# Chunked delta-rule attention on one core: solving values and keys apart and passing the state through U, in place of a step matrix per chunk

**Profile.** The page is one execution under the profiler, slowest core; times in us unless marked ns, Lnnn a source line. Parts: engine busy times, 40 slices in busy tenths (PEclk is TensorE's granted clock), DMA queues, the critical chain, the costliest instruction groups (busy, mean ns, idle before and its releaser), DMA issues. The chain is left out here.

```text
span 448.9 us, 13196 instructions
## 1 busy us (share of the span) xinstructions
PE 389.1 (87%) x5551; PEld 368.1 (82%) x5552; DVE 306.5 (68%) x566; ACT 221.7 (49%) x393; POOL 67.9 (15%) x76
## 2 busy tenths in 40 slices
PE   3296888899999799999899962699999998999991
PEld 3295878779998689999878962599999998999991
DVE  6999797978777769944326337785776876646650
ACT  3337332567622236631216734284695674547640
POOL 3101100000200000010000011713243243311211
PEclk9999999999999899999989995599999999999997
DMA  7995003297000383110330039527458468180000
GB/s 154 334 265 100 3 3 74 65 187 261 30 30 4 80 174 101 38 37 6 74 72 1 18 92 394 180 53 276 159 199 310 124 228 315 29 298 21 24 3 25
DMA packets 27876, 54.34 MB, mean 121 GB/s; under 512 B 4468, under 2 KB 21424, under 8 KB 27344
## 3 DMA queue, kind: packets, MB, share of 16 engines
q1 hardware_dynamic: 23648, 48.04, 35.8%
q0 software_dynamic: 3136, 4.73, 3.4%
q10 hardware_dynamic: 1040, 0.79, 0.8%
HBM read 44.30 MB, written 9.44 MB: 120 GB/s over the span
## 5 line engine op out<-in xcount | busy, mean ns | idle before, releaser
L1400 PE MATMUL PS<-xTh,w1h 128*128 128x224 f32 (+1 forms) x192 | 55.8, 291 | 3.7 <-DVE xTl L1308 1.8
L1401 PE MATMUL PS<-xTl,w1h 128*128 128x224 f32 (+1 forms) x192 | 55.1, 287 | 0.0
L1402 PE MATMUL PS<-xTh,w1l 128*128 128x224 f32 (+1 forms) x192 | 55.1, 287 | 0.0
L1011 PE MATMUL PS<-w_in_h,mlpT 128*128 128x512 f32 x144 | 48.9, 414 | 1.3 <-ACT GX L367 1.0
L1400 PE MATMUL PS<-w2h,hTh 128*128 128x384 f32 x136 | 46.1, 339 | 0.0
L1402 PE MATMUL PS<-w2h,hTl 128*128 128x384 f32 x136 | 45.5, 335 | 0.0
L1401 PE MATMUL PS<-w2l,hTh 128*128 128x384 f32 x136 | 45.5, 334 | 0.0
L1314 DVE SCALAR_TENSOR_TENSOR hTl<-PS,hTh 128x384 fp32r<-128x384 f32 x64 | 35.4, 553 | 12.1 <-ACT hTh L1174 11.6
L1400 PEld LDWEIGHTS PS<-xTh,w1h 128*128 128x128 f32 x192 | 37.7, 197 | 5.2 <-issue 2.3
L1174 ACT ACTIVATE hTh<-PS 128x384 fp32r<-128x384 f32 x64 | 31.7, 496 | 17.9 <-PE PS L1402 12.0
L1343 POOL DMA_INDIRECT out<-yo,oiu x24 | 24.3, 1010 | 96.8 <-ACT yo L1185 84.6
(11 more groups left out here) (180 smaller groups left out, 890.3 us busy)
## 6 DMA issues: line engine op xcount, KB each, us to landing
w1r<-w SPq DMA_DIRECT2D x8, 1536.0 KB, 6.5
w2r<-w SPq DMA_DIRECT2D x8, 1536.0 KB
KP<-kv SPq DMA_DIRECT2D x3, 1536.0 KB, 12.8
mlpT<-yT SPq DMA_DIRECT2D x12, 288.0 KB, 4.2
QT<-qt SPq DMA_DIRECT2D x6, 384.0 KB, 6.2
out<-zero SPq DMA_DIRECT2D x12, 192.0 KB, 4.1
x<-rowst SPq DMA_DIRECT2D x12, 192.0 KB, 1.9
XE<-w_out_t SPq DMA_DIRECT2D x1, 1536.0 KB, 6.5
```

What stands on the lines that cost most here:

```text
L1011: last = pe.matmul(PS[:, h_bank(n) + s, :], mlpT[:, n, x, c, :], w[:, c, o], start=(c == 0 and j == 0), stop=(c == KD - 1 and j == 2))
L1400: pe.matmul(out_ap, lhs[0], rhs[0], start=first, stop=False)
L1401: pe.matmul(out_ap, lhs[0], rhs[1], start=False, stop=False)
L1402: return pe.matmul(out_ap, lhs[1], rhs[0], start=False, stop=final)
```

**Starting point.**

| what | value |
|---|---|
| time, 3 runs | median 453.74 us (450.33 to 453.87) |
| profiled execution | 450.68 us, span 448.9 us |
| PE busy | 389.1 us (87%), 5551 instructions |
| DVE busy | 306.5 us (68%), 566 instructions |
| ACT busy | 221.7 us (49%), 393 instructions |
| POOL busy | 67.9 us (15%) |

**Task.**

```python
def _attn_ref(q, k, v, beta):                 # 2 batches, 8 heads, 768 tokens, 48 wide
    k_n = k / (norm(k) + 1e-06)
    state = zeros((B, H, D, D))
    for t in range(S):
        kt, vt, bt = k_n[:, :, t], v[:, :, t], beta[:, :, t, None]
        y[:, :, t] = einsum('bhd,bhde->bhe', q[:, :, t], state)
        v_old = einsum('bhde,bhd->bhe', state, kt)
        state = state + bt[..., None] * einsum('bhd,bhe->bhde', kt, vt - v_old)
    return y
# then, on the 1536 rows of 384: a SoLU MLP (384 -> 1024 -> 384: exp, times h, layer norm),
# then a top-1 mixture of 8 experts (relu, 384 -> 1024 -> 384) with a capacity of 384 rows
```

**Change tried.** The recurrence is written as U = TV - TK S and S' = S + K'U. `solve_values` puts TV into PSUM without closing the sum, and `take_state` adds -TK S to it there; `solve_keys` gives TK transposed, with the sign turned as ACT and DVE copy it out. `grow` adds K'U to a state that stays in one PSUM bank for each batch over the whole group; `seed_state` puts it there at the start of the second and third group. The outputs are S'Q, with the queries as loaded, and U'P. So each chunk has two copies in its chain: U and the state, both now by ACT. The step matrices, the corrected queries and DVE's copies of solutions and states go; the first chunk of all has no state and skips two products. Odd heads keep the two chunks of a tile in swapped halves of the partitions (the host swaps them). Grams, systems, roots and cross blocks of the third group move from the first attention stage to the end of the first MLP. ACT's share of the moves into the MLP's layout now stands behind `y_high(g, 2)`, where it stood behind `y_high(g, 1)` and `state(g, 1)`.

```diff
+        def place_of(c, par):
+
+            return c ^ par
+
+        def u_at(k, b):
+            t, c = divmod(k, 2)
+            return PS[:, 2 * t + b, NP * D * c:NP * D * (c + 1)].rearrange("p (a d) -> p a d", d=D)
+
+        def s_at(b):
+            return PS[:, 4 + b, 0:NP * D].rearrange("p (a d) -> p a d", d=D)
+
+        def xk_at(c):
+            return PS[:, 6 + c, :].rearrange("p (b a m) -> p b a m", b=B, m=CH)
 
         def y_at(k):
-            return PS[:, 4 * (k // 2) + 2 + k % 2, :].rearrange("p (b a m) -> p b a m", b=B, m=CH)
+            return PS[:, 6 + k % 2, :].rearrange("p (b a m) -> p b a m", b=B, m=CH)
...
+                def keys(g, t, c):
+                    act.wait_ge(k_solved, 4 * (TT * g + t + 1))
+                    if g == 0:
+                        act.wait_ge(w_lo, 1)
+                    act.activation(XK[0:R, t, c], xk_at(c)[0:R], ACT.Copy, scale=-1.0).then_inc(a_xk, 1)
+
+                def values(g, k):
+
+                    for b in range(B):
+                        act.wait_ge(u_done[b], 2 * (NC * g + k + 1))
+                        act.activation(U[:, k, b], u_at(k, b), ACT.Copy).then_inc(a_u[b], 1)
 
                 def state(g, k):
 
-                    act.wait_ge(step[1], 2 * (NC * g + k + 1))
-                    act.activation(St[0:R, slot(g, k + 1), 1], s_at(k, 1)[0:R], ACT.Copy).then_inc(a_s, 1)
+                    for b in range(B):
+                        act.wait_ge(s_done[b], 2 * (NC * g + k + 1))
+                        act.activation(St[0:R, slot(g, k + 1), b], s_at(b)[0:R], ACT.Copy).then_inc(a_s[b], 1)
 
                 def y_high(g, k):
                     act.wait_ge(yy[k], 2 * (g + 1))
...
                     act.activation(yT2[0:R, B * t:B * t + B, 0, :, chunk(c)], y_at(k)[0:R], ACT.Copy).then_inc(e_yh, 1)
 
                 def attention(g):
-                    later = g + 2 < GROUPS
-                    solution(g, 0)
+                    keys(g, 0, 0)
                     if g == 0:
                         w_in_high()
-                    solution(g, 2)
+                    values(g, 0)
+                    keys(g, 1, 0)
                     state(g, 0)
+                    values(g, 1)
+                    state(g, 1)
                     y_high(g, 0)
+                    values(g, 2)
+                    state(g, 2)
                     y_high(g, 1)
-                    state(g, 1)
+                    values(g, 3)
+                    state(g, 3)
+                    y_high(g, 2)
                     move_x(g, 0, row_pieces()[PIECES // 2:PIECES])
-                    if later:
-                        odd_blocks(g + 2)
-                    state(g, 2)
-                    if later:
-                        cross_blocks(g + 2)
-                    y_high(g, 2)
-                    state(g, 3)
                     y_high(g, 3)
...
                     mlp_rows(g, 0)
                     mlp_ln(g, 2, 0)
                     mlp_center(g, 3)
                     mlp_ln(g, 2, 1)
+                    if g + 2 < GROUPS:
+                        odd_blocks(g + 2)
                     mlp_var(g, 2)
+                    if g + 2 < GROUPS:
+                        cross_blocks(g + 2)
                     mlp_rows(g, 1)
                     mlp_var(g, 3)
+                    if g + 2 < GROUPS:
+                        roots(g + 2)
...
+                def keys(g, t, c):
+
+                    dve.wait_ge(k_solved, 4 * (TT * g + t + 1))
+                    dve.tensor_scalar(XK[0:R, t, c], xk_at(c)[0:R], -1.0, None, ALU.mult).then_inc(d_xk, 1)
 
                 def y_low(g, k):
                     dve.wait_ge(e_yh, NC * g + k + 1)
...
                     if ahead:
                         scales(g + 1)
                         lower(g + 1)
-                    solution(g, 1)
-                    if ahead:
-                        fold_steps(3)
-                    solution(g, 3)
-                    query(g, 0, 0)
-                    step_matrix(g, 0, 0)
-                    query(g, 0, 1)
-                    step_matrix(g, 0, 1)
+                    keys(g, 0, 1)
                     if g == 0:
                         w_in_low()
                     if ahead:
+                        fold_steps(3)
+                    keys(g, 1, 1)
+                    if ahead:
                         fold_steps(2)
-                    query(g, 1, 0)
-                    state(g, 0)
-                    step_matrix(g, 1, 0)
-                    query(g, 1, 1)
+                        fold_steps(1)
+                        rows_of_t(1)
+                    y_low(g, 0)
                     if ahead:
-                        fold_steps(1)
-                    y_low(g, 0)
-                    state(g, 1)
+                        rows_of_t(2)
                     y_low(g, 1)
-                    step_matrix(g, 1, 1)
-                    if ahead:
-                        rows_of_t(1)
-                        rows_of_t(2)
-                    state(g, 2)
-                    if g + 2 < GROUPS:
-                        systems(g + 2)
                     if ahead:
                         rows_of_t(3)
                     y_low(g, 2)
...
+                    if g + 2 < GROUPS:
+                        systems(g + 2)
+                        place_rows(g + 1)
+                        scale_v(g + 1)
+                        mlp_lo(g, 3, 0)
+                        mask_scores(g + 1, 0)
+                        mask_scores(g + 1, 1)
+                    elif ahead:
                         mask_scores(g + 1, 0)
                         place_rows(g + 1)
-                    mlp_lo(g, 3, 0)
-                    if ahead:
+                        mlp_lo(g, 3, 0)
                         scale_v(g + 1)
                         mask_scores(g + 1, 1)
+                    else:
+                        mlp_lo(g, 3, 0)
                     mlp_lo(g, 3, 1)
...
+                    if g and g + 1 < GROUPS:
+                        pe.wait_ge(e_gx, g + 2)
...
+                def solve_values(g, k):
+
+                    t, c = divmod(k, 2)
+                    done = u_done if g == 0 and k == 0 else None
+                    for b, a, final in by_turns():
+                        for par in range(2):
+                            u = unit(B * t + b, par, a)
+                            o = chunk(place_of(c, par))
+                            last = pe.matmul(u_at(k, b)[o, a], TT64[o, u].rearrange("p s i -> p (s i)"), KP[o, u, V0:K0], start=(c == 0 and a == 0), stop=False, skip_group_check=True)
+                            if done and a == NP - 1:
+                                last.then_inc(done[b], 1)
+                            elif final:
+                                last.then_inc(v_solved, 1)
+
+                def solve_keys(g, t):
 
                     for b, a, final in by_turns():
                         for c in range(2):
                             for par in range(2):
                                 u = unit(B * t + b, par, a)
-                                last = pe.matmul(gs_at(t, c)[half(par), b, a], X[chunk(c), u, D:2 * D], KP[chunk(c), u, K0:W3], start=True, stop=True)
+                                o = chunk(place_of(c, par))
+                                last = pe.matmul(xk_at(c)[half(par), b, a], KP[o, u, K0:S0], TT64[o, u].rearrange("p s i -> p (s i)"), start=True, stop=True)
                                 if final:
-                                    last.then_inc(gw[t], 1)
-
+                                    last.then_inc(k_solved, 1)
+
+                def seed_state(g):
+
+                    pe.wait_ge(s_clear, 1)
+                    for b in range(B):
+                        pe.wait_ge(a_s[b], NC * g)
+                        for par in range(2):
+                            last = pe.matmul(s_at(b)[half(par)], eye2[half(par)], St[half(par), slot(g, 0), b], start=True, stop=False, skip_group_check=True)
+                    last.then_inc(seeded, 1)
+
+                def take_state(g, k):
+
+                    t, c = divmod(k, 2)
+                    at = NC * g + k
+                    pe.wait_ge(v_solved, 2 * at)
+                    for b in range(B):
+                        pe.wait_ge(a_s[b], at)
+                        for a in range(NP):
+                            for par in range(2):
+                                o = chunk(place_of(c, par))
+                                last = pe.matmul(u_at(k, b)[o, a], XK[half(par), t, c, b, a], St[half(par), slot(g, k), b, a], start=False, stop=True, skip_group_check=True)
+                                if a == NP - 1:
+                                    last.then_inc(u_done[b], 1)
+
+                def grow(g, k):
+
+                    t, c = divmod(k, 2)
+                    at = NC * g + k
+                    for b in range(B):
+                        pe.wait_ge(a_u[b], at + 1)
+                        for a in range(NP):
```

(182 more changed lines are left out.)

40 lines of the change are left out of this document (7 added, 33 removed).

**After the run.** Run time went up by 1.9%.

The changed kernel takes 461.93 us (median of 10 runs, 456.53 to 465.14), the kernel before 452.97 us (10 runs, 450.16 to 459.33). The ratio is 1.0188, 95% interval 1.0139 to 1.0237: about 8.5 us slower. The medians are over all ten runs, the ratio compares the means of the runs that lie within 1.5% of the fastest of their kernel. The profiled executions are 461.74 and 450.68 us, spans 460.0 and 448.9 us.

What follows compares the result with a forecast made beforehand. PE was taken to bound attention and MLP. Three groups at 3 x (3 - 1) us plus about 1 us of clock or late moves were put at +5 to +6 us on 453.74, taken as +5: 458.5 us, range 451 to 464.

Steps and rivals of the forecast that it cites:

- three groups with 3 us of wait less 1 us of gain: Per group: 3 us of PE wait at the MLP entry, less 1 us gained; written as 3 x (3 - 1) us.
- The step on the moves: At each MLP entry: ACT issues three moves late, landing takes 2.0 to 6.1 us, so PE stands 2 to 4 us.
- About 1 us of slower clock or late second-half moves: Added once to the three groups' sum: about 1 us for a slower clock or late second-half moves.
- one wait of 1.5 us for the last triangular blocks: End of the first group's MLP: PE gains a wait of about 1.5 us, which no MLP matmuls cover.
- The gain: Attention stage of each later group: 1 us gained, as solve records save about 1.9 us and TK's copy costs about 0.9.
- a first copy of TK: Attention stage, before the state is taken: this copy stands open, costing about 0.9 us.
- the other stages keep their size: Attention's PE work: only the 128 solve records of a group shrink, about 1.9 us; other stages save nothing.
- The way to the other side: Attention stages: DVE hand-offs' 3 us of PE idle each goes, moves land early; about 447 us; faster by over 1%: 0.15.

**Why the prediction was right on the direction and the time, and wrong on where the time went.**

The prediction was 458.5 us, range 451 to 464, slower by over 1% the likeliest; measured were 461.93 us, with a ratio of 1.0188. The direction and the range hold. The forecast loss was about 5 us, the measured one 8.5 us. The sum did not add up as written: three groups with 3 us of wait less 1 us of gain, and 1 us of clock, make 7 us, not 5 to 6, of which it then took 5.

That the time came near is in part luck. The three groups were priced alike, at 2 us each. In the profiles the first group, attention and MLP, lost 9.9 us, and the second and third together 0.4 us where 4 us were forecast: a cost that was missed and a gain that was too small made up for each other.

**The main cause.** The new recurrence takes less PE time; the order of work that came with it makes PE wait, and lets its clock fall to half, at two kinds of places. With the outputs of the first two chunks and their moves done earlier, and the end of the first MLP in another order, the same recurrence took 444.11 us, ratio 0.9817 to the kernel before, in place of 1.0188. The larger place is the entry of each MLP: undone alone, the ratio fell by 0.0237 (10.3 us by the medians). The smaller is the end of the first MLP: 0.0116 (7.5 us by the medians). With both undone it fell by 0.0371 (17.8 us).

**The step on the moves was right.** It said that ACT's three moves, put behind the high copy of the third chunk, land 2 to 4 us after PE has finished attention. The trace shows waits of 3.3, 2.8 and 3.1 us at the three entries. Earlier outputs and moves took them down to 0.7 us in all. ACT's place in the order is not the whole of it: SP's three moves, too, began about 2 us later than before at the first entry (73.83 for 71.64 us), since the second chunk's remainder came later, and in the run with only the end of the first MLP reordered SP and ACT both began at 73.5 us there and PE still waited 5.4 us. The fixed part of a transfer bears on this: the shortest time from issue to landing was 2.0 us. The Trainium skill, "DMA: Bandwidth & Descriptors", Anatomy of one DMA, gives about 2.0 us of setup and completion for a transfer on another issue path; the 2.0 us here is of the same size.

**The clock behind those waits was mis-sized.** "About 1 us of slower clock or late second-half moves" stood in the sum. Extra matmuls that kept PE at work through the waits left the start of the MLP where it was and brought its first transposes 2.7, 1.6 and 1.5 us nearer to it, 5.8 us in all. Behind a wait the 512-column matmuls took 0.63 us, with the extra matmuls 0.40 us. The kernel before paid part of this too: its second MLP started at a clock of 0.72 to 0.85, and against the kernel with the extra matmuls it lost 3.2 us in the same stretches. So the change itself cost 2.6 us by the clock, not 1.

**The end of the first MLP was mis-sized most.** The prediction gave it one wait of 1.5 us for the last triangular blocks. That wait came, 1.50 us. Not seen were the waits for the last tile and what a half clock does there. The third group's copies add about 4 us to ACT, which also has the roots with their table load of 1.28 us right ahead of the last tile's first high part: PE waited 1.58 us for it, and with the copies left out that wait was gone, though the load stayed. For the second high part PE waited 2.09 us, because the products between the blocks now stand behind the first half of the last down product, and nothing covers ACT's copy of them. The clock was at half from about 131 to 144 us, into the next attention stage. The first MLP stage went from 44.98 to 57.16 us, of which 2.1 us are grams that came from the attention stage and 2.2 us the clock behind its entry. With that preparation left out of both kernels, the distance of the six stages fell from 10.3 to 5.2 us; with another order, and the roots last, the kernel took 454.37 us in place of 461.93. The Trainium skill, "ScalarE: Activation LUTs", What ACT_TABLE_LOAD costs, gives about 1283 ns for the load, and the trace agrees with 1.28 us. The load is no new cost, as the kernel before has it in the first MLP too, at 107.89 us; only its place is new.

**The gain was mis-sized too, the other way.** The prediction allowed 1 us for each later group, from the narrower solve matmuls (1.9 us) less a first copy of TK for which PE would stand (0.9 us), and said that the other stages keep their size. In the third attention stage, at full clock, PE's busy time fell from 23.54 to 20.25 us, 3.3 us, and PE stood 0.2 us for that copy. Without its wait of 3.1 us for the moves the stage would be 22.1 us, 4.1 us less than before. With outputs and moves early the second and third attention stage took 23.41 and 22.47 us, for 26.53 and 26.15 before. One stage did not keep its size: the products with 112 columns took 1.73 us for 62 records, and those that replace them, with 64 columns, 1.07 us, twice in a group, or 1.3 us; copying the state into PSUM takes 0.8 us of it back. Added up line by line, PE's products in that stage fell only from 26.6 to 25.3 us, so the other 2 us of the 3.3 are a greater overlap of neighbouring products; what made them overlap more was not tried alone.

**The way to the other side** (about 447 us, if DVE's hand-offs went and the moves landed early) described a kernel that is possible: the two repairs together reach 444.11 us. It did not happen because the moves landed late and the end of the first MLP grew.

**What stays open.** The first attention stage runs at a clock of 0.74 to 0.94 in every form of the changed kernel, where the kernel before has 1.00. PE stands there 1.4 us for DVE's copy of TK and 1.1 us for ACT's copy of U, which queues behind the copy of `w_in`. How much a repair of that alone would bring was not tried. The shares of the two causes are from runs that spread by 6 to 10 us, and by the ratios the smaller one is 5 us and not 7.5; their sum is firmer than either. Nor is all of the 1.8% by which the repaired kernel beats the one before shown to be the recurrence: its second and third MLP are 1.1 us shorter each, as they start at a clock that the kernel before did not have there, and no such repair was tried on the kernel before.

**What to carry to other kernels.**

When a recurrence is rewritten, list what leaves the stage (outputs, moves, table loads) and when, beside what enters it: the third attention stage had 3.3 us less PE work and became 1.0 us shorter, since PE stood 3.1 us for three small transfers, issued about 2 us before the end of its work, where it had been about 9 us. Where PE hands over through transfers, finish their source several PE steps before the end of the stage; letting an idle queue issue them all went with that here. A wait of 3 us on PE cost 1.5 to 2.7 us beyond its length, since the work behind it started at half clock; price it from the matmul durations on either side of the wait. And price each group by itself: the first one, which carried the moved preparation, had nearly all the loss.

**What the runs showed of the hardware.**

Behind waits of 3.3, 2.8 and 3.1 us, at all three entries, the granted clock was at half (1.2 in place of 2.4 GHz; 0.63 us and 0.40 us for the same matmul). It was seen behind shorter pauses too: after PE had stood 1.4 us and 1.1 us in the first attention stage, the clock read 0.50 from 60 to 68 us, though PE was busy for all of these 8 us with matmuls of 48 and 64 columns. It is not so in every execution: with the third group's preparation left out, PE stood 1.3 and 0.4 us in the same stage and the clock read 1.00 from 52 to 76 us. And the clock can hide what an edit does: without 128 gram records the first attention stage of the kernel before took 32.41 us in place of 32.19 us, at a mean clock of 0.87 in place of 1.00.
